# Late weight pieces two steps earlier, and the flag read at the end, in a two-MLP kernel

### What does this kernel compute?

```python
state = zeros                                   # attention: a gated recurrence over 768 steps
for t in range(S):
    state = f[:, :, t, :, None] * state + k[:, :, t] (x) v[:, :, t]
    y[:, :, t] = q[:, :, t] @ state             # f = 1 / (1 + exp(-f_logit))
x = y.transpose(0, 2, 1, 3).reshape(3072, 384)
h = x @ w_in                                    # first MLP, 384 -> 2048 -> 384
g = where(h >= 1, h, where(h <= -1, 0, (h + 1) ** 2 / 4))
x = g @ w_out
h = x @ w_in2                                   # second MLP, same shapes
P = a[0] + a[1] * h + a[2] * h**2 + a[3] * h**3
Q = 1 + abs(b[0]) * abs(h) + abs(b[1]) * h**2
return (P / (Q + 1e-06)) @ w_out2
```

### What does the change do?

Three edits. The table of late pieces is replaced by a plain range, so pieces 10 to 15 are split in steps 0 to 5, where pieces 14 and 15 used to be split in steps 7 and 8. ACT's unrolled steps ahead of its loop end at step 5 in place of step 8, and its loop begins at step 6 in place of 9. ACT reads the flag behind the loop in place of ahead of step 0, without a wait for flag_set. SyncE issues the last block's stores before it reads the flag, and waits for all stores once, ahead of the conditional branch.

```diff
-LATE_PIECES = {0: [10], 1: [11], 2: [12], 3: [13], 7: [14], 8: [15]}
...
             store2(BLOCKS - 2)
+            store2(BLOCKS - 1)
             sp.wait_ge(flag_set, 1)
             flag = sp.value_load(okflag[0:1, 0:1], min_val=0, max_val=P)
-            store2(BLOCKS - 1)
+            sp.wait_ge(stored2, 16 * KT * BLOCKS)
             with sp.If(flag < P):
-                sp.wait_ge(stored2, 16 * KT * BLOCKS)
                 general.sync_program(sp, qT, kT, fT, vT, xT, x1T, w1, w2, outT)
-
-            sp.wait_ge(stored2, 16 * KT * BLOCKS)
...
-            for off in range(UNITS + 1):                      # gpsimd
-                rational_step(0, off, LATE_PIECES.get(off, ()))
-            run2(pool, rational_step, UNITS + 1, UNITS + 2, done=UNITS + 1, peel=1)
+            late_pieces = range(len(STEPS2), PIECES)
+            for off, piece in enumerate(late_pieces):
+                rational_step(0, off, [piece])
+            run2(pool, rational_step, 1 + UNITS, UNITS + 2, done=len(late_pieces), peel=1)
...
-            act.wait_ge(flag_set, 1)                          # scalar
+            late_pieces = range(len(STEPS2), PIECES)
+            for off, piece in enumerate(late_pieces):
+                rational_step(0, off, [piece], ends_first=(off == LAG2 - 1))
+            run2(act, rational_step, 2 + R2, UNITS + LAG2, done=len(late_pieces), peel=1)
             flag = act.value_load(okflag[0:1, 0:1], min_val=0, max_val=P)
-            for off in range(UNITS + 1):
-                rational_step(0, off, LATE_PIECES.get(off, ()), ends_first=(off == LAG2 - 1))
-            run2(act, rational_step, UNITS + 1, UNITS + LAG2, done=UNITS + 1, peel=1)
```

### What did one profiled run look like?

The page is one execution under the profiler, slowest core; times in us unless marked ns, Lnnn a source line. Parts: engine busy times, 40 slices in busy tenths (PEclk is TensorE's granted clock), DMA queues, the critical chain, the costliest instruction groups (busy, mean ns, idle before and its releaser), DMA issues.

```text
span 927.5 us, 12921 instructions
## 1 busy us (share of the span) xinstructions
PE 897.3 (97%) x4626; PEld 740.9 (80%) x4626; DVE 666.8 (72%) x813; ACT 632.6 (68%) x821; POOL 278.0 (30%) x202
## 2 busy tenths in 40 slices
PE   3799999999999999999999999999999999999997
PEld 3578888888888888888887887888888888888885
DVE  7866655655566555565434599999989889989884
ACT  5566665555555555555477798888788788888872
POOL 3454500000000100000035465745334254343233
PEclk9899999999999999999999999999999999999999
DMA  6434313111211211120123311001001001000001
GB/s 191 120 100 127 103 35 88 57 44 57 64 35 35 86 36 35 52 77 1 69 69 88 111 29 55 26 34 34 0 34 34 10 24 34 33 1 0 34 1 37
DMA packets 27511, 48.68 MB, mean 52 GB/s; under 512 B 5312, under 2 KB 8384, under 8 KB 27456
## 3 DMA queue, kind: packets, MB, share of 16 engines
q1 hardware_dynamic: 27456, 48.00, 17.2%
HBM read 36.18 MB, written 9.44 MB: 49 GB/s over the span
## 4 chain that ended last, share of the span: by engine, by line
PE 81%; DVE 8%; ACT 4%; issue 4%; POOL 2%; DMA 1%; POOLq 0%; SPq 0%; DVEq 0%; ACTq 0%
PE acc L1123 18%; PE acc L1167 18%; PE h_pair L1106 17%; PE at_pair L1145 10%; PE h_pair L1145 10%; PE at_pair L1048 2%; PE at_pair L1067 2%; PE at_pair L1062 2%; DVE growth L842 2%; PE at_bank L1076 1%; DVE g L913 1%; POOL g_lo L553 1%; ACT t L660 1%; ACT t L657 1%; PE at_bank L1032 1%
## 5 line engine op out<-in xcount | busy, mean ns | idle before, releaser
L553 POOL TENSOR_TENSOR g_lo<-g,g_hi 128x1024 fp32r<-128x1024 f32 x48 | 116.8, 2433 | 217.1 <-DVE t L942 212.7
L913 DVE SCALAR_TENSOR_TENSOR g<-h_pair,t 128x512 f32<-128x512 f32 x96 | 66.4, 691 | 148.4 <-ACT t L660 148.2
L657 ACT ACTIVATE t<-h_pair,half 128x512 f32<-128x512 f32 x96 | 66.0, 688 | 108.1 <-PE h_pair L1106 107.0
L512 POOL TENSOR_TENSOR k_s<-k_in,growth 128x512 f32<-128x512 f32 x22 | 29.0, 1316 | 295.4 <-DVE growth L842 294.7
L1106 PE MATMUL h_pair<-x_hi,w_hi 128*128 128x512 f32 x288 | 113.6, 395 | 3.8 <-DVE x_lo L906 3.4
L1167 PE MATMUL acc<-g_hi,w_hi 128*128 128x512 f32 x288 | 112.5, 391 | 1.9 <-POOL g_lo L553 1.9
L1106 PE MATMUL h_pair<-x_hi,w_lo 128*128 128x512 f32 x288 | 112.9, 392 | 0.0
L1106 PE MATMUL h_pair<-x_lo,w_hi 128*128 128x512 f32 x288 | 112.9, 392 | 0.0
L1167 PE MATMUL acc<-g_lo,w_hi 128*128 128x512 f32 x288 | 112.1, 389 | 0.0
L1167 PE MATMUL acc<-g_hi,w_lo 128*128 128x512 f32 x288 | 112.1, 389 | 0.0
L1123 PE MATMUL acc<-g_hi,w_hi 128*128 128x512 f32 x264 | 107.2, 406 | 0.0
(11 more groups left out here) (142 smaller groups left out, 2061.3 us busy)
## 6 DMA issues: line engine op xcount, KB each, us to landing
w_raw<-w SPq DMA_DIRECT2D x32, 384.0 KB, 3.5
f_in<-fC SPq DMA_DIRECT2D x48, 96.0 KB, 2.8
k_in<-kC SPq DMA_DIRECT2D x48, 96.0 KB, 2.5
q_in<-qC SPq DMA_DIRECT2D x48, 96.0 KB, 2.3
mlp_out<-o_sb SPq DMA_DIRECT2D x18, 256.0 KB, 3.5
x_raw<-mlp_out SPq DMA_DIRECT2D x6, 768.0 KB, 4.5
outT<-o_sb SPq DMA_DIRECT2D x18, 256.0 KB, 2.0
v_in<-vC SPq DMA_DIRECT2D x22, 192.0 KB, 2.5
```

The source lines that it names most:

```text
L553: nc.gpsimd.tensor_tensor(g2_lo[r][:, :, :], g2[r][:, :, :], g2_hi[r][:, :, :].bitcast(F32), ALU.subtract).then_inc(lo2_ready, 1)
L657: nc.scalar.activation(t1[n % 2][:, :], h1[n % 2], ACT.Relu, scale=0.5, bias=half[:, :]).then_inc(relu1_ready, 1)
L913: nc.vector.scalar_tensor_tensor(out=g1[n % 2][:, :], in0=h1[n % 2], scalar=1.0, in1=t1[n % 2][:, :], op0=ALU.max, op1=ALU.min).then_inc(g ...
```

### What were the times without the change?

| what | value |
|---|---|
| time, median of 3 runs | 928.93 us |
| time of the profiled execution | 929.21 us |
| its span | 927.5 us |
| PE (TensorE matmul) busy | 897.3 us, 97% |
| DVE busy | 666.8 us, 72% |
| ACT busy | 632.6 us, 68% |
| POOL busy | 278.0 us, 30% |
| the last three stores of outT, issue | from 921.09 us on, over 3.05 us |
| last copy of a result (ACT o_sb, line 693) | at 923.19 us, 0.60 us |

### Did it help?

New time over old: 1.0077, so slower.

The changed kernel took 938.53 us (median of 8 runs, 933.91 to 939.01), the kernel before 929.67 us in the same comparison (8 runs, 928.72 to 932.28). The ratio on record is 1.0077, 95% interval 1.0061 to 1.0091, which is 7.2 us (5.7 to 8.5). It isn't the quotient of these two medians, which is 1.0095: the record lists 22 executions of the changed kernel in all, 933.91 to 939.09 us, with a median of 937.45. By the ratio the kernel is slower by about 7 us, where about 1 us was forecast.

A forecast was written before the change was run, and what follows sets the result against it. The prediction took TensorE as the limit from the second MLP's step 8 on, with DVE setting the pace before it. 928.93 + 0.9 (later x_lo) + 0.2 (SyncE's branch) gave about 930.0 us, 8 times in 10 between 929.0 and 931.5.

The forecast's parts named there:

- TensorE is the limit from block 1 of the second MLP on: From 577.34 us, where the second MLP's step 8 begins, TensorE runs without a gap to about 900 us.
- taking the splits out of steps 7 and 8: Second MLP, steps 7 and 8: taking the last two weight pieces out gains nothing.
- a delay of block 1's x_lo: TensorE starts block 1 as much later as x_lo comes, and nothing behind it gives the time back.
- ACT's two more casts there: Steps 4 and 5: ACT has room for its two 0.83 us casts.
- Its flag read: ACT's flag load: not on the path at the entry; at the end it runs while the last store is in flight.
- ACT's earlier loop: ACT's loop edge moves to steps 13/14, off the path.
- the x_lo of step 6: Step 6: g_lo and x_lo follow DVE's delay of 0.8 to 1.0 us one for one.
- The length of a step with a weight split and an x piece: Steps 4 and 5: a DVE step meeting both should last about 8.8 us, against 8.31 with only an x piece.
- the two moved splits would make DVE 0.8 to 1.0 us later: Two steps with both a weight split and an x piece put DVE 0.8 to 1.0 us later at step 6.
- the x piece fall on DVE's PSUM operations: Steps 4 and 5: the x piece falls mostly on DVE's PSUM operations, so a step lasts about 8.8 us.
- the exposed branch: SyncE at the end: its conditional branch, no longer hidden behind the store, costs an estimated 0.1 to 0.4 us more.

### Why was the prediction wrong?

**The main cause.** Moving the splits of the last two weight pieces from steps 7 and 8 into steps 4 and 5 makes POOL the slowest engine there, and the last low part of the next block's input (x_lo), for which TensorE waits, comes later. The move alone, made in the kernel before, cost 3.8 us of time (ratio 1.0041, interval 1.0026 to 1.0057), in the profile 2.7 us of later start and 2.7 us of slow clock behind it. SyncE's edit, the wait for all stores ahead of the conditional branch, alone cost 1.9 us (1.0020, interval 1.0009 to 1.0030). Together 5.7 us, and 7.2 us (5.7 to 8.5) were measured for the whole change. The 1.5 us between them lie within the intervals and are assigned to nothing.

**What was right.** TensorE is the limit from block 1 of the second MLP on, so taking the splits out of steps 7 and 8 gained nothing, and a delay of block 1's x_lo was never given back: from the end of its first 18 matmuls to the last result copy, both kernels take the same 341.5 us. POOL, which needs ACT's casts, had no idle time in steps 4 and 5, so ACT's two more casts there held nothing up. Its flag read cost next to nothing; with the read moved alone, the tail behind the last copy was 3.87 us against 3.71, in one execution. ACT's earlier loop was not run alone; the 341.5 us show no cost of it. That the delay would come through the x_lo of step 6 was right too.

**The length of a step with a weight split and an x piece: 9.66 us, where 8.8 was forecast.** The forecast held that the two moved splits would make DVE 0.8 to 1.0 us later. It started from DVE, the engine that set the pace, and added what POOL's operations would slow it by. It did not add up POOL's own step. All three numbers stood in the trace of before: g_lo (the low part of the rational function's result) 2.42, a weight split 5.10, an x piece 2.28 us, together 9.80, against a step of 8.3. With all three in one step POOL runs from 556.4 to 580.3 us without idle time, where in the kernel before it is idle for 1.25 us in a step with a weight split and for 3.65 us in one with an x piece. So the two steps cost 2 x 1.35 = 2.7 us and not 0.9. With one piece moved there was one step of 9.66 us followed by one of 8.30, and TensorE waited 1.9 us; with both moved, 3.2 us (before, 0.6).

These lengths are already those of POOL beside a busy DVE. In the kernel before, the same operations are on record with these times, first at the end of the first MLP, where DVE is busy for 3.16 of 8 us (476 to 484 us), then in the second, where it is busy nearly all the time:

```profile
480.19 2.13 POOL L532 TENSOR_TENSOR w_lo<-w_raw,w_hi 128x256 fp32r<-128x256 f32 x3 [3.53 <-PE h_pair L1106]
482.28 1.30 POOL L542 TENSOR_TENSOR x_lo<-x_raw,x_hi 128x512 fp32r<-128x512 f32 x1
...
572.28 2.42 POOL L553 TENSOR_TENSOR g_lo<-g,g_hi 128x1024 fp32r<-128x1024 f32 x1 [3.65 <-DVE t L942]
574.66 2.28 POOL L542 TENSOR_TENSOR x_lo<-x_raw,x_hi 128x512 fp32r<-128x512 f32 x1
```

The split takes 5.10 us in place of 2.13 and the x piece 2.28 in place of 1.30. The sum of 9.80 us comes out right (9.66) only with the lengths of the second MLP.

The forecast also had the x piece fall on DVE's PSUM operations and so cost almost nothing. It fell there in part, but pushed g_lo out of that place. In the changed kernel DVE's timeline reads (start us, us):

```profile
558.60 1.30 DVE L953 SCALAR_TENSOR_TENSOR g<-g,a_bc,t 128x1024 f32<-128x1024 f32 x1
559.82 1.76 DVE L929 SCALAR_TENSOR_TENSOR s<-s,b_abs,g 128x1024 f32<-128x1024 f32 x1
...
563.30 1.66 DVE L938 SCALAR_TENSOR_TENSOR t<-s,t 128x1024 f32<-128x1024 f32 x1
564.88 1.21 DVE L943 TENSOR_TENSOR g<-h_pair,g 128x1024 f32<-128x1024 f32 x1
566.12 1.28 DVE L947 SCALAR_TENSOR_TENSOR g<-g,a_bc,h_pair 128x1024 f32<-128x1024 f32 x1
567.32 2.24 DVE L953 SCALAR_TENSOR_TENSOR g<-g,a_bc,t 128x1024 f32<-128x1024 f32 x1
```

The two operations that read h from PSUM keep their 1.21 and 1.28 us while POOL works beside them. Those with both tensors in SBUF don't: L953 took 2.24 us where it took 1.30 in the step before. There g_lo ran from 556.40 to 558.81 us and was nearly done when L953 began at 558.60; now it waits its turn behind the x piece, runs from 566.07 to 568.48, and L953 begins in its midst, at 567.32. The Trainium skill's page "SBUF — State Buffer", section "SBUF: two separate sides", says that a GpSimd operation that reads SBUF and a DVE operation with two SBUF inputs take a shared port pair as an exclusive lock. The trace agrees: only such operations are stretched, L953 ends at 569.56 us, 1.08 us behind the g_lo in its way, and x_lo, on record from 563.83 us with 2.29 us, ends 1.16 us behind DVE's L938 (564.96), near the 1.30 us that it takes in the first MLP.

**The clock was left out.** No term stood for what a longer wait does to TensorE. TensorE waited 3.2 us, its granted clock fell from 1.00 to 0.50, and the 18 matmuls behind it took 7.11 us in place of 4.39: 2.7 us, as much as the delay itself. With 12 idle-filling matmuls put into the wait, 18 matmuls took 4.35 us again at a clock of 1.00, and the ratio to before was 1.0037 in place of 1.0077. The page "TensorE: Matmul & The Clock Gate" of the Trainium skill (Part 1: The HAM clock gate) says that an idle array goes to 1.2 GHz and a busy one back to 2.4. The trace agrees: matmuls follow each other 0.43 us apart behind the wait (581.32 and 581.75) and 0.23 to 0.24 us apart again at 587 us.

**The tail: 2.2 us, where 0.2 was forecast.** The tail is the time from the end of the last result copy to the end of the span, and the forecast put 0.1 to 0.4 us for the exposed branch. SyncE's conditional branch over the general program used to be taken while the last store was in flight; now it comes behind the wait for that store. With the wait moved ahead of the branch and the flag still read early, the tail was 5.7 us; with the read moved as well, 6.2; in the kernels that keep the wait behind the branch, 3.7 to 3.9. So the step that failed is the price of the branch: the forecast had no row for one and took it for nearly free. "Advanced Engine Details and Errata" of the Trainium skill, section "Control Flow Timing", gives about 108 ns for a compare-and-branch. The 2.0 us measured here, for the branch and whatever comes with it behind the wait, are far above that, and the measurement decides. What those 2 us consist of was not tried.

**What stays open.** With one piece moved the timed runs show 2.9 us (1.0031, interval 1.0018 to 1.0043), its trace 1.35 us. The difference would fit a clock that falls in some executions after a wait of 1.9 us, but no trace shows it. With both moved it is the other way round: 3.8 us timed, 5.4 in the trace. There one of ten executions had a mean granted clock of 0.998, too high for such a fall, so the price of the clock isn't paid every time; how often is not known.

### What carries over to other kernels?

Before work is moved into a step, add up what each engine has in that step, the idle ones too: an engine that is 30% busy over the whole kernel can be full in some steps of it, and that sum (9.80 us against 8.3) needs only the rows of before, taken from the stage in question (a split that takes 2.13 us in the first MLP takes 5.10 in the second). Where TensorE is the limit to the end, a wait costs itself and, when it is long, the clock behind it as well; in the two traces here that doubled 2.7 us. In this kernel it also paid to have the conditional branch, though it is never entered, where a transfer is in flight anyway, and the wait for the transfer behind it: 1.8 to 1.9 us of time by two runs.

### What did the runs show of the hardware?

A wait of 1.9 us left TensorE's clock at 1.00 in the one execution on record, behind waits of 3.2 us it was 0.50 in both executions profiled. Filling such a wait with matmuls whose result nobody reads made the kernel faster, from 1.0077 to 1.0037 of the time before. A conditional branch over a long body, put behind SyncE's wait for a DMA, made the tail 2.0 us longer (5.7 in place of 3.7). Beside a busy DVE, POOL's subtraction of a weight piece took 5.10 us in place of 2.13, and DVE's operations with two SBUF inputs up to 2.3 us in place of 1.3, while those that read PSUM kept 1.21 and 1.28 us.
